# Seven block products out of sums for the first products of a dense stage, in two groups of 768 tokens

**Profile.** One profiled execution on the slowest core, in us unless ns is written; L12 is line 12 of the kernel. 1 busy time (PEld: TensorE's weight loads), 2 busy tenths in 40 slices (PEclk: granted clock), 3 DMA queues, 4 the chain that ended last, 5 costly groups with the idle time before them and its releaser, 6 DMA issues.

```text
span 482.3 us, 7869 instructions
## 1 busy us (share of the span) xinstructions
PE 472.4 (98%) x2924; PEld 407.1 (84%) x2925; DVE 251.5 (52%) x442; ACT 204.6 (42%) x340; POOL 53.3 (11%) x73
## 2 busy tenths in 40 slices
PE   8999999999999999999999999999999999999994
PEld 4878779999999999998888887888888888888883
DVE  7569776766664445345444444444444545444431
ACT  7455474235254244245444334443344443333430
POOL 4553700050000000000000003000000030000003
PEclk9999999999999999999999999999999999999998
DMA  7999897450292432422223333422222244300002
GB/s 255 310 342 277 287 278 265 159 147 1 90 347 89 138 124 89 172 87 89 87 89 114 117 111 124 145 88 88 88 87 89 87 174 139 119 6 1 1 0 87
DMA packets 46261, 64.96 MB, mean 135 GB/s; under 512 B 2833, under 2 KB 30354, under 8 KB 46226
## 3 DMA queue, kind: packets, MB, share of 16 engines
q1 hardware_dynamic: 37762, 54.66, 33.7%
q0 software_dynamic: 1920, 6.29, 3.9%
q10 hardware_dynamic: 6544, 3.54, 2.4%
HBM read 57.80 MB, written 6.29 MB: 133 GB/s over the span
## 4 chain that ended last, share of the span: by engine, by line
PE 91%; DMA 4%; ACT 1%; POOL 1%; issue 1%; DVE 1%; SPq 0%; ACTq 0%; POOLq 0%
PE ps L1180 14%; PE ps L1182 14%; PE ps L1181 14%; PE ps L1148 14%; PE ps L1150 14%; PE ps L1149 14%; PE ps L1014 2%; DMA w_raw<-in_moe_w 1%; PE ps L1045 1%; PE ps L1041 1%; PE ps L1108 1%; DMA rows<-x_scratch,ids 1%; DMA x_scratch<-stage 1%; PE ps L1025 1%; DMA mask<-powers 1%
## 5 line engine op out<-in xcount | busy, mean ns | idle before, releaser
L873 DVE TENSOR_TENSOR w_lo<-w_raw,w_hi 128x1024 fp32r<-128x1024 f32 x80 | 94.7, 1222 | 63.8 <-ACT w_hi L536 63.7
L1148 PE MATMUL ps<-x_hi,w_hi 128*128 128x512 f32 (+2 forms) x320 | 120.2, 376 | 0.5 <-DVE h_lo L911 0.5
L1150 PE MATMUL ps<-x_hi,w_lo 128*128 128x512 f32 (+2 forms) x320 | 119.2, 373 | 0.0
L1149 PE MATMUL ps<-x_lo,w_hi 128*128 128x512 f32 (+2 forms) x320 | 118.8, 371 | 0.0
L536 ACT ACTIVATE w_hi<-w_raw 128x1024 fp32r<-128x1024 f32 x80 | 80.7, 1052 | 55.2 <-PE ps L1182 50.6
L969 DVE SCALAR_TENSOR_TENSOR stage<-stage,ps 128x512 f32<-128x512 f32 x48 | 33.0, 687 | 101.6 <-ACT stage L629 100.6
L629 ACT ACTIVATE stage<-ps,half 128x512 f32<-128x512 f32 x48 | 33.1, 689 | 117.6 <-PE ps L1150 117.6
L1180 PE MATMUL ps<-w_hi,h_hi 128*128 128x512 f32 x192 | 76.1, 396 | 0.0
L1182 PE MATMUL ps<-w_hi,h_lo 128*128 128x512 f32 x192 | 75.5, 393 | 0.0
L1181 PE MATMUL ps<-w_lo,h_hi 128*128 128x512 f32 x192 | 74.7, 389 | 0.0
L1148 PEld LDWEIGHTS ps<-x_hi,w_hi 128*128 128x128 f32 x320 | 60.0, 187 | 8.6 <-DVE w_lo L873 0.7
(11 more groups left out here) (148 smaller groups left out, 447.6 us busy)
## 6 DMA issues: line engine op xcount, KB each, us to landing
w_raw<-in_moe_w SPq DMA_DIRECT2D x32, 512.0 KB, 5.9
w_raw<-in_moe_w_in SPq DMA_DIRECT2D x24, 512.0 KB, 3.4
w_raw<-in_moe_w_out SPq DMA_DIRECT2D x24, 512.0 KB, 4.8
qk_in<-in_qk SPq DMA_DIRECT2D x16, 384.0 KB, 5.4
kv_in<-in_kv SPq DMA_DIRECT2D x15, 384.0 KB, 5.2
x_scratch<-stage ACTq DMA_DIRECT2D x16, 192.0 KB, 5.0
kv_in<-in_kv ACTq DMA_DIRECT2D x1, 384.0 KB, 2.9
mask<-powers SPq DMA_DIRECT2D x6, 64.0 KB, 4.9
```

Of the source, the lines that this page charges most:

```text
L873: dve.tensor_tensor(w_lo[p % 2][:, part, :], w_raw[p % 4][:, part, :], w_hi[p % 2][:, part, :].bitcast(F32), ALU.subtract).then_inc(s_wlo, 1)
L1148: pe.matmul(bank_out, sh_, mh_, start=(z == 0), stop=False)
L1149: pe.matmul(bank_out, sh_, ml_, start=False, stop=False)
L1150: ins = pe.matmul(bank_out, sl_, mh_, start=False, stop=(z == len(pairs) - 1))
```

**Starting point.**

| what | value |
| --- | --- |
| median of 3 runs | 484.02 us (483.97 to 484.07) |
| the profiled execution's own time | 484.05 us |
| its span in the trace | 482.3 us |
| TensorE busy (PE) | 472.4 us, 98% |
| VectorE busy (DVE) | 251.5 us, 52% |
| ScalarE busy (ACT) | 204.6 us, 42% |
| GpSimd busy (POOL) | 53.3 us, 11% |
| granted TensorE clock, mean | 0.996 |

**Computes.**

```
h = x @ w_in                      # 1536 x 512 by 512 x 2048
relu6 = np.clip(h + 3.0, 0.0, 6.0)
g = h * relu6 / 6.0
return (g @ w_out)                # 1536 x 2048 by 2048 x 512
```

**Patch.** The groups become two of 768 tokens, halved into 384. A round is now a pair of feature blocks (256 features) by 768 tokens; there are 16 rounds, 8 for each group. The first product of a round is a 2 x 2 by 2 x 2 block product: two halves of the features and of the inner 512, two halves of the tokens. From round 2 on it is made as seven block products of sums and differences in place of eight (six matmuls of 384 columns each), in two PSUM banks, with ScalarE's copies (snapshots) of three partial sums and VectorE's additions to them. Rounds 0 and 1 make the eight plain. GpSimd makes the differences of the tokens, VectorE the sums of the weights, and both are split in a high and a low part like all else. The second products keep their number and width, into six banks. The second products of a round come after the first products of the round behind it.

```diff
-GROUP = 512
+GROUP = 768
...
+    HALF = GRP // 2
+    NTG = GRP // P
+    NPG = J2 // 2
+    NQ = NGRP * NPG
...
-        y = rows[:, 0:4, :]
+        y = rows
-        stage = sb("stage", [P, 4, GRP])
-        xo = stage[:, :, 0:CW]
-        relu6 = stage[:, 0:2, :]
-        gated = stage[:, 2:4, :]
-        xT = sb("xT", [P, 2, CW])
+        stage = sb("stage", [P, 4, HALF])
+        xo = stage
+        gated = stage
+        hinged = [in_lane[:, :, :].rearrange("p t i -> p (t i)").bitcast(F32), slot_work[:, 0:HALF]]
+        sums = sb("sums", [P, 2, CW])
+        differences = rows[:, :, :].rearrange("p t d -> p (t d)").rearrange("p (k c i) -> p k c i", k=4, c=2)
...
+        def block_place(q, b):
+            f, t = (b // 2, b % 2) if q < 2 else ((0, 0), (1, 1), (0, 1), (1, 0))[b]
+            return 2 * (q % 2) + f, slice(t * HALF, (t + 1) * HALF)
+        def sum_place(x, q):
+            return x[:, 2 * (q % 2):2 * (q % 2) + 2, T:T + CW]
+        def difference_place(x, g, k):
+            if g and k < 2:
+                return x[:, 0:2, k * GRP + HALF:k * GRP + 2 * HALF]
+            k -= 2 * g
+            return x[:, k // 2 * 2:k // 2 * 2 + 2, T + SLOT + k % 2 * SLOT:T + SLOT + k % 2 * SLOT + HALF]
+        def first_done(eng, q):
+            if q < 2:
+                eng.wait_ge(s_u, 4 * q + 4)
+            else:
+                eng.wait_ge(s_p, 7 * (q - 1))
...
+            def token_differences(g):
+                near, far = slice(g * GRP, g * GRP + HALF), slice(g * GRP + HALF, (g + 1) * GRP)
+                hi, lo = x_hi[:, :, :].bitcast(F32), x_lo[:, :, :].bitcast(F32)
+                t1, t2, t3, t4 = (differences[:, k, :, :] for k in range(4))
+                up, down = slice(0, 2), slice(2, 4)
+                before = 10 * g
+                pool.tensor_tensor(t1, hi[:, up, far], hi[:, up, near], ALU.subtract).then_inc(s_tr, 1)
+                pool.tensor_tensor(t3, lo[:, up, far], lo[:, up, near], ALU.subtract).then_inc(s_tr, 1)
+                pool.wait_ge(s_tr, before + 2)
+                pool.tensor_tensor(t1, t1, t3, ALU.add).then_inc(s_tr, 1)
+                pool.wait_ge(s_tr, before + 3)
+                pool.tensor_tensor(t2, hi[:, down, far], t1, ALU.subtract).then_inc(s_tr, 1)
+                pool.tensor_tensor(t3, hi[:, down, far], hi[:, up, far], ALU.subtract).then_inc(s_tr, 1)
+                pool.tensor_tensor(t4, lo[:, down, far], lo[:, up, far], ALU.subtract).then_inc(s_tr, 1)
+                pool.wait_ge(s_tr, before + 4)
+                pool.tensor_tensor(t2, t2, lo[:, down, far], ALU.add).then_inc(s_tr, 1)
+                pool.wait_ge(s_tr, before + 6)
+                pool.tensor_tensor(t3, t3, t4, ALU.add).then_inc(s_tr, 1)
+                pool.wait_ge(s_tr, before + 8)
+                pool.tensor_tensor(t4, hi[:, down, near], t2, ALU.subtract).then_inc(s_tr, 1)
+                pool.wait_ge(s_tr, before + 9)
+                pool.tensor_tensor(t4, t4, lo[:, down, near], ALU.add).then_inc(s_tr, 1)
...
+            def split_hi(q, part):
+                act.wait_ge(s_w[q % 4][part], 16 * (n_slot + q // 4 + 1))
+                if part == 0:
+                    first_done(act, q - 2)
+                    act.wait_ge(s_sum, 4 * (q - 1))
+                elif q >= 2:
+                    act.wait_ge(s_q, q - 1)
+                act.activation(w_hi[q % 2][:, part, :], w_raw[q % 4][:, part, :], ACTF.Copy).then_inc(s_vhi, 1)
+            def sums_hi(q):
+                first_done(act, q - 2)
+                act.wait_ge(s_sum, 4 * (q - 1))
+                act.activation(sum_place(x_hi, q), sums[:, :, :], ACTF.Copy).then_inc(s_ehi, 1)
+            def differences_hi(g, k):
+                act.wait_ge(s_tr, 10 * g + (3, 7, 8, 10)[k])
+                if g:
+                    if k < 2:
+                        act.wait_ge(s_tr, 18)
+                    else:
+                        act.wait_ge(s_p, 7 * (NPG - 3) + 4)
+                act.activation(difference_place(x_hi, g, k), differences[:, k, :, :], ACTF.Copy).then_inc(s_thi, 1)
+            def snapshot(q, product, bank, b):
+                act.wait_ge(s_p, 7 * (q - 2) + product)
+                act.wait_ge(s_glo, 4 * (q - 1) + b + 1)
+                act.activation(gated[:, b, :], ps[:, HB + bank, 0:HALF], ACTF.Copy).then_inc(s_snap, 1)
+            def hinge(q, b):
+                v = 4 * q + b
+                if v >= 2:
+                    act.wait_ge(s_gt, v - 1)
+                if q < 2:
+                    act.wait_ge(s_u, v + 1)
+                    source = ps[:, HB + b % 2, 0:HALF]
+                elif b < 3:
+                    act.wait_ge(s_c, 3 * (q - 2) + b + 1)
+                    source = gated[:, b, :]
+                else:
+                    act.wait_ge(s_p, 7 * (q - 1))
+                    source = ps[:, HB, 0:HALF]
+                act.activation(hinged[b % 2], source, ACTF.Relu, bias=half6[:, :], scale=SCALE6).then_inc(s_r6, 1)
+            def gated_hi(q, b):
+                j, cols = block_place(q, b)
+                act.wait_ge(s_gt, 4 * q + b + 1)
+                if q >= 2:
+                    act.wait_ge(s_q, q - 1)
+                act.activation(h_hi[:, j, cols], gated[:, b, :], ACTF.Copy).then_inc(s_ghi, 1)
+            def token_tiles_even(g):
+                if g:
+                    act.wait_ge(s_yf, g)
+                else:
+                    act.wait_ge(s_tlo, 8)
+                for t in range(0, NTG, 2):
+                    act.wait_ge(s_acc, (NTG - 1) * g + t + 1)
+                    act.activation(y[:, t, :], ps[:, ACG + t, :], ACTF.Copy).then_inc(s_ya, 1)
+            for q in range(NQ):
+                if q < 2:
+                    hinge(q, 0)
+                    if q:
+                        split_hi(q, 1)
+                    hinge(q, 1)
+                    gated_hi(q, 0)
+                    hinge(q, 2)
+                    gated_hi(q, 1)
+                    hinge(q, 3)
+                    gated_hi(q, 2)
+                    split_hi(q + 2, 0)
+                    gated_hi(q, 3)
+                    sums_hi(q + 2)
+                    differences_hi(0, 2 * q)
+                    differences_hi(0, 2 * q + 1)
+                else:
+                    snapshot(q, 1, 0, 0)
+                    split_hi(q, 1)
+                    snapshot(q, 3, 0, 2)
+                    snapshot(q, 4, 1, 1)
+                    hinge(q, 0)
+                    hinge(q, 1)
+                    gated_hi(q, 0)
+                    hinge(q, 2)
+                    hinge(q, 3)
+                    gated_hi(q, 1)
+                    if q == NPG - 1:
+                        differences_hi(1, 2)
+                        differences_hi(1, 3)
+                    if q + 2 < NQ:
+                        split_hi(q + 2, 0)
+                    gated_hi(q, 2)
+                    gated_hi(q, 3)
+                    if q + 2 < NQ:
+                        sums_hi(q + 2)
+                    if q == 5:
+                        differences_hi(1, 0)
+                        differences_hi(1, 1)
+                if q == NPG:
+                    token_tiles_even(0)
+            token_tiles_even(NGRP - 1)
...
+            def split_lo(q, part):
+                dve.wait_ge(s_vhi, min(2 * q, 2 * NQ - 3) if part else 2 * q - 3)
+                dve.tensor_tensor(w_lo[q % 2][:, part, :], w_raw[q % 4][:, part, :],
+                                  w_hi[q % 2][:, part, :].bitcast(F32), ALU.subtract).then_inc(s_vlo, 1)
+            def weight_sums(q):
+                w = w_raw[q % 4][:, 0, :].rearrange("p (c f) -> p c f", c=KC)
+                a11, a12, a21, a22 = w[:, 0:2, 0:P], w[:, 2:4, 0:P], w[:, 0:2, P:2 * P], w[:, 2:4, P:2 * P]
+                s1, s2, s4 = (sums[:, :, k * P:(k + 1) * P] for k in range(3))
+                before = 4 * (q - 2)
+                dve.wait_ge(s_w[q % 4][0], 16 * (n_slot + q // 4 + 1))
+                if q >= 3:
+                    dve.wait_ge(s_elo, q - 2)
+                dve.tensor_tensor(s1, a21, a22, ALU.add).then_inc(s_sum, 1)
+                dve.wait_ge(s_sum, before + 1)
+                dve.tensor_tensor(s2, s1, a11, ALU.subtract).then_inc(s_sum, 1)
+                dve.tensor_tensor(a21, a11, a21, ALU.subtract).then_inc(s_sum, 1)
+                dve.wait_ge(s_sum, before + 2)
+                dve.tensor_tensor(s4, a12, s2, ALU.subtract).then_inc(s_sum, 1)
+            def sums_lo(q):
+                dve.wait_ge(s_ehi, q - 1)
+                dve.tensor_tensor(sum_place(x_lo, q), sums[:, :, :], sum_place(x_hi, q).bitcast(F32), ALU.subtract)                   .then_inc(s_elo, 1)
+            def differences_lo(g, k):
+                dve.wait_ge(s_thi, 4 * g + k + 1)
+                dve.tensor_tensor(difference_place(x_lo, g, k), differences[:, k, :, :],
+                                  difference_place(x_hi, g, k).bitcast(F32), ALU.subtract).then_inc(s_tlo, 1)
+            def add_snapshot(q, product, bank, shot, b):
```

(228 more changed lines are left out.)

50 lines of the change are left out of this document (10 added, 40 removed).

**After the run.** New time over old: 1.0047, so close to no change.

The changed kernel took 486.22 us (median of 12 runs, 485.00 to 489.14) against 484.04 us (median of 12 runs) for the kernel before: ratio 1.0047, 95% interval 1.0035 to 1.0058. It is slower by about 2.2 us, where 475.4 us had been forecast.

What follows compares the result with a forecast made beforehand. The prediction took TensorE to set the last stage's time: 484.0 - 16.6 (narrower first products) + 6.5 (waits in rounds 0 and 1) + 1.5 (handover misses) = 475.4 us, range 471.5 to 481.0 us.

Steps and rivals of the forecast that it cites:

- Fewer columns for TensorE: Last stage, first products: 130.8 us at 512 columns become 684 of 384 columns at 0.167 us, 114.2 us; 16.6 us less.
- VectorE's work fits into a round: Last stage after rounds 0 and 1: VectorE's about 11 us of work fits into a round of 15.2 us.
- Waits in the first rounds: Last stage: TensorE waits 1 us in round 0 and 5.5 us in round 1, adding 6.5 us.
- Bank handovers inside a round: Two alternating banks: copy and handover take 0.75 to 0.9 us, under the block's 1.0 us; 1.5 us allowed for misses.
- The strongest way to the slower side: Bank handovers miss by 0.3 us at four places of 14 rounds (16.8 us), giving 490.7 us; chance of slower 0.06.

**Why the prediction was wrong.**

The forecast was 475.4 us and faster; the kernel took 486.2 us and is slower. The main cause: the differences of tokens that GpSimd makes for the second group read SBUF for 22 us, VectorE's instructions with two SBUF inputs take up to four times as long beside them, and TensorE waits 7.0 us for VectorE and then runs for 5.3 us at half clock. With these differences made on 16 columns only (the other columns left out) the kernel took 477.2 us, which is inside the range of 471.5 to 481.0 us that had been forecast.

**Fewer columns for TensorE: right in kind, the spacing mis-sized.** 1,152 products of 512 columns become 576 of them and 684 of 384. The forecast put the narrow ones at 0.167 us and gained 16.6 us on the first products. They came at 0.174 us, 119.0 us in all against 114.2. The mistake in this term is how the 0.167 was made: stretches of 10 us were divided by the number of records in them (0.174 us for 400 columns), but records that only reach into the stretch were counted with those that begin in it. Start to start, the 400-column products of the kernel before were 0.180 us apart, and its 512-column ones in the last stage 0.230, not 0.227. With block products of 320 columns the starts were 0.147 us apart, so columns set the spacing at 0.42 ns each, and a line through 400 and 512 columns read start to start would have met 384 well. Before, the first half took 132.5 us instead of the 130.8 reckoned, so the gain there was 13.5 us, and 1.5 us more came from the second half, whose spacing fell from 0.230 to 0.2275 us; why it fell, no run shows. With the two longer waits taken out (the 16 columns for GpSimd, and another order of VectorE's and ScalarE's queues), the kernel took 471.1 us, 13.1 us less than before. This term missed by about 3 us and does not turn the sign. The Trainium skill, "TensorE: Matmul & The Clock Gate", section "Back-to-back issue gap", states N / 2.4 + 2.5 ns for an isolated product of N columns. For 384 columns that is 162.5 ns, an estimate by the formula of the Trainium skill; this trace has 174 ns in a stream with a weight load for each, and the measurement decides.

**VectorE's work fits into a round: wrong, and the main cause.** The forecast took every VectorE instruction at 0.15 us plus 1.05 ns a column, also beside the new work of GpSimd, to which it gave no price at all. Alone, VectorE's work is as reckoned: about 11 us a round were forecast, and in the later round from 299.02 to 314.50 us VectorE is busy for 11.1 of 15.5 us. Beside GpSimd it is not. GpSimd's ten subtractions and additions for the second group's token differences, two inputs of 768 columns each, run for 22 us from 243 us on. Beside them VectorE's 384-column instructions with both inputs in SBUF take up to 2.2 us in place of 0.55, and a 1,024-column split 2.9 us in place of 1.2; the one that reads PSUM still takes 0.54 us. TensorE then waits 7.0 us in round 3 (the fourth of the stage) and after it makes 16 spacings at half clock (2.5 us more). With these ten instructions cut to 16 columns the kernel took 477.2 us, 9.0 us less and 1.5% faster than the kernel before. With the full ones held back until round 3's first products were done, it took 490.4 us, and the wait (now 11.4 us) moved a round on with them. With GpSimd filling the same tiles with a constant for 24 us, so that it writes and does not read, it took 477.5 us and VectorE kept its speed. The cause is GpSimd reading SBUF while VectorE reads it with two inputs. The Trainium skill, "SBUF — State Buffer", section "Who interferes with whom", says that a VectorE instruction with two SBUF inputs contends with a GpSimd instruction that reads SBUF, not with one that only writes it, because its second input comes through the read interface that both share. The runs agree with that rule: beside GpSimd's reads the two-input instructions went from 0.55 to 2.2 us, beside the fills they stayed at 0.55 us, and the one whose other input is PSUM stayed at 0.54 us.

**Waits in the first rounds: right in place and nearly in size.** Forecast were 1 us in round 0 and 5.5 us in round 1, for two PSUM banks in place of four and the sums ahead of the next gating in VectorE's queue. Measured were 0.75 and 4.5 us. With round 1's first two gatings moved ahead of round 0's sums in that queue, and GpSimd as it was, the kernel took 482.2 us, 4.0 us less, and the spacing there fell from 4.71 to 0.44 us. 2.2 us of it came back as a longer wait in round 3 (9.2 in place of 7.0 us). In the kernel without GpSimd's slowing the same move was worth 6.1 us (477.2 to 471.1), so the two causes together are worth 15.2 us, more than 9.0 and 4.0 apart.

**The clock: left out.** With each of the two long waits the granted clock fell to 1.2 GHz (0.50 in the trace) and starts were 0.32 us apart, which cost 1.6 and 2.5 us. Behind waits of 0.2 to 0.8 us it stayed at 2.4 GHz.

**Bank handovers inside a round: right.** They were the way in which the forecast saw the kernel slower, with 0.3 us at four places of 14 rounds; in the sum they had an allowance of 1.5 us. They did not miss: a whole later round took from 299.02 to 314.50 us, 15.5 us, which is 42 x 0.174 + 36 x 0.2275 us with nothing left over. The strongest way to the slower side was not this one but one that was not named.

The sum with the measured terms: 484.0 - 13.5 (first products) - 1.5 (second products) + 12.3 (waits) + 4.1 (half clock) = 485.4 us, against 486.2 measured. Of the 16.4 us of waits and half clock 9.0 go with GpSimd's reads, and without these the kernel is faster than before. The profiled execution took 485.9 us, and its last stage began 0.4 us later than before. From 475.4 us the sum gets there by 1.6 us less gain on the products, 1.2 us less of waits in rounds 0 and 1, none of the 1.5 us for handovers, and 7.0 us of waiting and 4.1 us of slower clock that had no term (475.4 + 1.6 - 1.2 - 1.5 + 7.0 + 4.1 = 485.4).

**What to carry to other kernels.**

Before giving GpSimd work "for free", look at what VectorE does in the same stretch: if GpSimd reads SBUF and VectorE's instructions read SBUF twice, price VectorE's at what they took here beside instructions of GpSimd of 1.9 to 2.7 us: up to 2.0 us in place of 0.42, 2.2 in place of 0.55, 2.9 in place of 1.2. Then place the work where VectorE has slack for that, or let one of VectorE's inputs be in PSUM. Where one engine's queue feeds another through two banks, put what frees a bank ahead of work that nobody waits for yet; here that alone was worth 4 to 6 us. Read spacings from start to start, and not from a count of records in a short stretch.

**What was not expected of the hardware.**

- The slowing is hard on short instructions: four weight sums of 256 columns took about 1.9 us each in place of 0.42 when GpSimd's 2 us instructions ran beside them. The ten GpSimd instructions of the first group (144.7 to 167.9 us, during the expert stage) also stretched VectorE's 1,024-column splits, two of them taking 5.4 us together in place of 2.4, without TensorE waiting at all: there VectorE had the slack. The 400-column instructions between them, with one input in PSUM, stayed at 0.56 to 0.57 us.
- GpSimd's own two-input instructions of 768 columns took from 1.85 to 2.8 us, in both places, so its time is not a fixed price either.
- A wait of TensorE costs more than its length, by 1.6 us behind the one of 4.5 us and 2.5 us behind the one of 7.0 us. Behind the shorter one the clock was still at 2.4 GHz when TensorE began again, fell to 1.2 within the first microsecond and was back at 233 us; in the longer one it had fallen before TensorE began again.
